# Where the first x tiles are split and where the last y is waited for, at the seam of two stages

**Profiler page.** How to read it: one execution, slowest core, us unless ns; L and a number is a source line. 1 busy time by engine, 2 the same in 40 slices (tenths; PEclk the granted TensorE clock), 3 DMA queues, 4 the chain that set the end, 5 groups by cost and what they waited for, 6 DMA issues and landing times. The chain is left out here.

```text
span 920.3 us, 20206 instructions
## 1 busy us (share of the span) xinstructions
PE 845.6 (92%) x8578; PEld 734.1 (80%) x8578; DVE 546.6 (59%) x928; ACT 387.0 (42%) x668; POOL 192.8 (21%) x184
## 2 busy tenths in 40 slices
PE   1799999999999999769999999999769999999998
PEld 1698888888888889658888888888647888888886
DVE  6577867776777676565345354263497547374442
ACT  6755465547554564553132232141144334243321
POOL 2453424353336233031011010020170000000000
PEclk9999999999999999979999999999969999999999
DMA  9622323222312220031000000000000000000000
GB/s 234 235 59 76 81 61 80 95 61 63 77 54 51 66 74 7 6 133 69 1 1 0 0 0 0 0 1 1 1 1 1 34 1 35 35 1 35 1 35 34
DMA packets 17232, 41.34 MB, mean 45 GB/s; under 512 B 2688, under 2 KB 7424, under 8 KB 16000
## 3 DMA queue, kind: packets, MB, share of 16 engines
q1 hardware_dynamic: 17152, 40.17, 15.4%
HBM read 34.27 MB, written 4.72 MB: 42 GB/s over the span
## 5 line engine op out<-in xcount | busy, mean ns | idle before, releaser
L324 DVE TENSOR_TENSOR joined<-bank,level_mask 128x512 f16<-128x512 f32 x144 | 94.8, 693 | 59.6 <-PE bank L558 57.3
L461 ACT ACTIVATE inv<-bank 128x512 f16<-128x512 f32 x120 | 66.2, 595 | 58.8 <-PE bank L574 58.6
L231 POOL TENSOR_TENSOR ib<-neg_b,id 128x512 f16<-128x512 f32 x48 | 60.1, 1278 | 139.2 <-DVE neg_b L315 139.2
L465 ACT ACTIVATE inv_t<-bank 128x512 f16<-128x512 f32 x144 | 79.0, 614 | 0.0
L1235 ACT ACTIVATE kr<-bank 128x512 f32<-128x512 f32 x48 | 28.4, 594 | 96.5 <-PE bank L733 96.5
L1325 DVE TENSOR_TENSOR sq<-kr 128x512 f32<-128x512 f32 x48 | 35.3, 738 | 52.4 <-ACT kr L1235 52.2
L731 PE MATMUL bank<-w_in_hi,x_tile_hi 128*128 128x512 f32 x144 | 57.7, 401 | 9.1 <-DVE x_tile_lo L982 9.1
L972 POOL TENSOR_TENSOR rstd<-vareps,neg_half 128x1 f32<-128x1 f32 x24 | 23.7, 987 | 193.8 <-DVE vareps L994 193.8
L224 POOL TENSOR_TENSOR coef_upper<-upper,coef_neg 128x512 f32<-128x512 f32 x48 | 49.5, 1062 | 59.3 <-DVE coef_neg L308 59.3
L955 ACT ACTIVATE gT_hi<-bank 128x512 fp32r<-128x512 f32 x24 | 13.9, 597 | 108.0 <-PE bank L869 108.0
L731 PE MATMUL bank<-k_hi,w_v_hi 128*128 128x512 f32 x144 | 56.3, 391 | 1.3 <-DVE k_lo L1330 0.7
(11 more groups left out here) (162 smaller groups left out, 2136.5 us busy)
## 6 DMA issues: line engine op xcount, KB each, us to landing
kq<-in_kq SPq DMA_DIRECT2D x24, 384.0 KB, 6.1
k_row<-in_k_row SPq DMA_DIRECT2D x12, 512.0 KB, 3.4
k_all<-in_k_tok SPq DMA_DIRECT2D x4, 1152.0 KB, 6.0
v_row<-in_v_row SPq DMA_DIRECT2D x12, 384.0 KB, 3.6
out_dram<-o_sb SPq DMA_DIRECT2D x6, 768.0 KB, 3.3
raw<-in_w_sg SPq DMA_DIRECT2D x1, 2304.0 KB, 19.3
raw<-in_w_in SPq DMA_DIRECT2D x1, 1536.0 KB, 14.0
raw<-in_w_k SPq DMA_DIRECT2D x1, 1536.0 KB, 6.3
```

The source lines that it names most:

```text
L231: nc.gpsimd.tensor_tensor(ib16[:, lane, half(e), :], neg_b[q % 2][:, lane, half(e), :], id32[:].unsqueeze(1).to_broadcast([P, 4, P]), ALU. ...
L324: nc.vector.tensor_tensor(blocks(joined[lv][:, lane], lv, 0), packed(bank_a[lane], lv), mask, ALU.mult).then_inc(join_ready[lane], 1)
L461: nc.scalar.activation(blocks(inv[:, lane], lv, 0), packed(bank_a[lane], lv), ACT.Copy).then_inc(inv_ready[lane], 1)
L465: nc.scalar.activation(blocks(inv_t[:, lane], lv, 1), packed(bank_b[lane], lv), ACT.Copy).then_inc(invt_ready[lane], 1)
```

**Timings so far.**

| what | value |
|---|---|
| time, median of 3 (lowest, highest) | 922.2 us (922.0, 929.75) |
| profiled execution's own time | 922.12 us |
| its span | 920.3 us |
| mean granted TensorE clock | 0.985 |
| TensorE busy | 845.6 us (92%) |
| VectorE busy | 546.6 us (59%) |
| ScalarE busy | 387.0 us (42%) |
| GpSimd busy | 192.8 us (21%) |

**Computes.**

```python
def reference(q, k, v, beta, moe, moe2):
    # 1. attention with a delta rule: per batch (4) and head (8, of 48), over 768 tokens
    y[:, :, t] = einsum('bhd,bhde->bhe', q[:, :, t], state)
    v_old = einsum('bhde,bhd->bhe', state, k_n[:, :, t])
    state = state + beta_t * einsum('bhd,bhe->bhde', k_n[:, :, t], v[:, :, t] - v_old)
    # 2. spatial stage, x = y as (4, 768, 384)
    h = gelu(x @ w_in)                      # 384 -> 1024
    u, v = h[..., :512], h[..., 512:]
    v_n = layer_norm(v) * g_ln
    v_s = einsum('ts,bsd->btd', w_sg, v_n) + b_sg[None, :, None]
    x = x + (u * v_s) @ w_out               # 512 -> 384
    # 3. channel mix
    k = relu(xk @ w_k); r = sigmoid(xr @ w_r)   # xk, xr: x mixed with the token before
    return r * (k * k @ w_v)
```

**Modification.** The copies of the first two x tiles into their high parts (ScalarE) and the differences that make the low parts (VectorE) move from the spatial block's beginning into attention's last step. Their buffers lie where `ib16` and `inv` of attention were, which now stand first. The differences of `w_in` move from the end of VectorE's program into the last step, between its updates and its reads of the scores. The wait for the last y's stores is no longer at the end of the queue engine's program in attention; ScalarE waits for it before the x tiles of the next batch. `y_last` and the semaphores move to the storage that outlives the block.

```diff
@@ attention, sync
                 store_y(i)
-            sp.wait_ge(y_stored, NST * NS)
+            assert NST * NS == keep["n_stores"]
@@ attention, vector
+            def weights_low(c):
+                w_hi, w_lo = keep["w_in"]
+                dve.wait_ge(in_hi, c + 1)
+                nc.vector.tensor_tensor(w_lo[:, c, :], weights[0][0][:, c, :], w_hi[:, c, :].bitcast(fp32), ALU.subtract)
+
+            def tile_low(t):
+                x_hi, x_lo = keep["x_tile"]
+                dve.wait_ge(keep["x_hi"], t + 1)
+                nc.vector.tensor_tensor(x_lo[:, t], xT[:, :, 1 + t * P:1 + (t + 1) * P], x_hi[:, t].bitcast(fp32),
+                                        ALU.subtract).then_inc(keep["x_lo"], 1)
...
                     update(i, 1)
+                if not prepare:
+                    weights_low(0)
...
                     if advance and lv == 2:
                         read_scores(i, 0)
+                        if not prepare:
+                            weights_low(1)
                     if advance and lv == 3:
                         read_scores(i, 1)
+                        if not prepare:
+                            weights_low(2)
+                            tile_low(0)
+                            tile_low(1)
...
             step(NS - 1, prepare=False)
-            w_hi, w_lo = keep["w_in"]
-            for c in range(n.KT):
-                dve.wait_ge(in_hi, c + 1)
-                nc.vector.tensor_tensor(w_lo[:, c, :], weights[0][0][:, c, :], w_hi[:, c, :].bitcast(fp32), ALU.subtract)
@@ attention, scalar
             for c in range(n.KT):
                 nc.scalar.activation(keep["w_in"][0][:, c, :], weights[0][0][:, c, :], ACT.Copy).then_inc(in_hi, 1)
+            for t in range(2):
+                nc.scalar.activation(keep["x_tile"][0][:, t], xT[:, :, 1 + t * P:1 + (t + 1) * P], ACT.Copy).then_inc(keep["x_hi"], 1)
             for lane in LANES:
                 read_y(NS - 1, lane)
@@ spatial, scalar
-            x_part(0, 0)
-            x_part(0, 1)
...
                     if i == HT and not isinstance(b, int):
+                        act.wait_ge(keep["y_stored"], keep["n_stores"])
                         x_part(b + 1, 0)
                         x_part(b + 1, 1)
```

More of the change, by code:

```diff
@@ L47, in sb @@
             return ctx.enter_context(nc.sbuf_tensor(name, shape, dt))
+        ib16 = sb("ib16", [P, NLANE, n.H, P], fp16)
+        inv = sb("inv", [P, NLANE, n.H, P], fp16)
         level_mask = sb("level_mask", [P, NL, HD], fp16)
@@ L66, in attention @@
         neg_b = [sb(f"neg_b{i}", [P, NLANE, n.H, P]) for i in range(2)]
-        ib16 = sb("ib16", [P, NLANE, n.H, P], fp16)
-        inv = sb("inv", [P, NLANE, n.H, P], fp16)
         inv_t = sb("inv_t", [P, NLANE, n.H, P], fp16)
@@ L78, in attention @@
         state = sb("state", [P, NLANE, n.NP, P])
-        y_last = sb("y_last", [P, NLANE, P])
+        y_last = keep["y_last"]
         kq_in = [sem("kq_in_even"), sem("kq_in_odd")]
@@ L98, in attention @@
         scores_done, scores_ready = lane_sems("scores_done"), lane_sems("scores_ready")
-        y_done, y_read, y_stored = lane_sems("y_done"), lane_sems("y_read"), sem("y_stored")
+        y_done, y_read, y_stored = lane_sems("y_done"), lane_sems("y_read"), keep["y_stored"]
         in_hi = sem("in_hi")
@@ L790, in parts @@
             return sb(name + "_hi", shape, fp32r), sb(name + "_lo", shape, fp32r)
+        sb("place_of_x_tile", [P, 4, n.KT, P])
+        x_tile = keep["x_tile"]
         w_in, w_sg, w_out = keep["w_in"], parts("w_sg", [P, n.CH, n.S]), parts("w_out", [P, n.FT, n.DM])
-        x_tile = parts("x_tile", [P, 2, n.KT, P])
         u = sb("u", [P, n.CH, n.FH])
@@ L804, in spatial @@
         out_in, out_hi, out_lo = sem("out_in"), sem("out_hi"), sem("out_lo")
-        x_hi, x_lo, half_ok = sem("x_hi"), sem("x_lo"), sem("half_ok")
+        x_hi, x_lo, half_ok = keep["x_hi"], keep["x_lo"], sem("half_ok")
         h_done, h_read, s_done, s_read = sem("h_done"), sem("h_read"), sem("s_done"), sem("s_read")
@@ L1418, in build @@
         keep = {
-            "raw": raw, "raw_at": raw_at, "g": sb("g", [P, n.FH]), "b_sg": sb("b_sg", [P, n.CH]), "mu": sb("mu", [P, 2, n.KT]),
+            "raw": raw, "raw_at": raw_at, "g": sb("g", [P, n.FH]), "b_sg": sb("b_sg", [P, n.CH]), "y_last": sb("y_last", [P, 2, P]), "mu": sb("mu", [P, 2, n.KT]),
             "id32": sb("id32", [P, P]), "xT": sb("xT", [P, n.KT, n.B * (n.S + 1)]),
             "weights_in": ctx.enter_context(nc.semaphore("weights_in")),
+            "y_stored": ctx.enter_context(nc.semaphore("y_stored")), "n_stores": 16 * 2 * (n.NP - 1) * n.B // 2 * n.CH,
+            "x_hi": ctx.enter_context(nc.semaphore("x_hi")), "x_lo": ctx.enter_context(nc.semaphore("x_lo")),
             "late_in": ctx.enter_context(nc.semaphore("late_in")),
@@ L1444, in build @@
                                                     offset=at + j * 4 * n.KT * n.F) for j, part in enumerate(("hi", "lo"))]
+            x_at = (nc.sbuf_base + 31) // 32 * 32
+            keep["x_tile"] = [nc.alloc_sbuf_tensor_at(f"x_tile_{part}", [P, 2, n.KT, P], mybir.dt.float32r,
+                                                      offset=x_at + j * 8 * n.KT * P) for j, part in enumerate(("hi", "lo"))]
             attention(nc, n, dram, keep, bank, weights)
```

**Outcome.** Run time stayed within half a per cent, down by 0.41%.

| | kernel before | changed kernel |
|---|---|---|
| median of 12 executions | 923.52 us | 920.62 us |
| lowest, highest | 922.0, 929.78 us | 919.08, 921.97 us |
| profiled execution, its span | 922.12, 920.3 us | 920.93, 919.1 us |

The ratio is 0.9959, with a 95% interval of 0.9939 to 0.9978: 2.0 to 5.6 us faster. The forecast started from the median of the first three executions, 922.2 us; over 12 the same kernel has 923.52.

What follows compares the result with a forecast made beforehand. The seam between attention and the spatial stage, where TensorE idles 7.5 us, was taken as held by the queue engine, then the first tile's split. Removing 1.2 + 1.2 = 2.4 us from 922.2 gave 919.8 us, range 916.9 to 922.0.

Steps and rivals of the forecast that it cites:

- within 1%: Whole kernel: time changes by no more than 1% either way, chance 0.95; faster by over 1% 0.02, slower 0.03.
- its two terms: Seam between attention and spatial stage: 1.2 us wait removed plus 1.2 us split of first x tile, 2.4 us.
- the whole 1.2 us of the wait: Attention's end, queue engine: the change removes the 1.2 us wait for the stores' landing; the six issues stay.
- the step that failed: Spatial stage's start: the first x tile's split, 1.2 us, leaves the first matmul's path; TensorE starts near 394.05.
- I expect the gain to be kept: Stage after the seam: it runs on the same supply of tiles, so the 2.4 us gain stays.
- The clock: Hole at the seam: about 5 us should still drop the clock; if not, about 2.75 us more return, giving 917.
- The slower rival: Attention's end, VectorE: two differences delay score reads 1.16 us each, clock costs 2.75 us: 924.9 us; no separate chance given.

**Why the prediction was right.**

The predicted time was 919.8 us (range 916.9 to 922.0), a gain of 2.4 us within 1%; 920.62 us was measured, and the lowest times of the two kernels are 2.9 us apart (922.0 and 919.08). The forecast was "within 1%", and the measured ratio is 0.9959. That 2.4 us came near 2.9 is in part luck: one of its two terms is right in kind and a little too large, the other was worth a third of its price where it was put, and most of the gain arose at a place that the prediction did not name.

**Main cause.** The spatial stage's third x tile reaches TensorE 2.9 us earlier, counted from ScalarE's last copy of y: at +16.86 us instead of +19.74. 0.98 us of it is the wait for the landing of the last stores, taken out of the way: with that wait moved alone, the block opened 0.99 us and the third tile came 0.98 us earlier, and the lowest time fell from 921.92 to 920.91 us. The other 1.89 us are VectorE's: with the tiles split early and the wait left in place, opening to third tile took 12.08 us instead of 13.97, and the lowest time was 920.05 us.

**What the wait was worth.** The prediction took the whole 1.2 us of the wait in the row; the block opened 0.99 us earlier, in the change and with the wait moved alone. From the end of the last issue to the opening it was 1.67 us with the wait (393.53 to 395.20) and 0.68 us without (393.60 to 394.28), where 1.67 less 1.2 would be 0.47.

**The first matmul: the step that failed.** The prediction added the split of the first tile, 1.2 us, and set TensorE's start at 394.05. It started at 395.14. TensorE starts 0.86 us behind ScalarE in the new block (0.77 to 0.78 in four other executions with the tiles split early) even with nothing to wait for; before, that lay hidden under the 1.26 us of splitting. So taking the split away brought the first matmul 0.4 us and not 1.2, and with the wait it gained 1.4 us, counted from the last copy of y, not 2.4.

**"I expect the gain to be kept": right in sign, wrong in mechanism.** The prediction let the rest of the stage follow the first matmul. The gain at the first matmul is not what counts, since TensorE waited 1.64 us for the third tile before and waits 1.34 us for it now. VectorE is last there. It has two tile differences (1.03 us) less in front of its w_sg work, and starts that work 0.84 us sooner after the opening (0.87 instead of 1.71 us).

GpSimd's 4.1 us instruction on w_out begins 6.7 us after the opening in both kernels, since it stands behind a load that is issued when the block opens. Before, it caught VectorE in the last w_sg difference (4.27 us instead of 0.95), with the layer norm still to do behind it, and the third tile's first matmul came 3.19 us behind GpSimd's end (405.98 and 409.17 us). Now it catches VectorE at the centring, the next tile's difference follows at once, and the matmul comes 1.25 us behind GpSimd's end (405.11 and 406.36 us). With that GpSimd instruction replaced by a fill that reads nothing, VectorE's centring went from 2.99 to 0.74 us, the six differences of the kernel before from 9.89 to 6.57 us, and TensorE's wait for the third tile vanished.

The Trainium skill, page "SBUF — State Buffer", section "SBUF: two separate sides", describes such a case: VectorE with two inputs in SBUF and a GpSimd operation that reads SBUF share a pair of ports, "an exclusive lock, not a bandwidth split". The traces agree: the 2.99 us instruction ends at 405.65, half a microsecond behind GpSimd's end at 405.11. The 1.89 us cast ahead of it, which also reads SBUF, stretched one w_sg difference from 0.95 to 2.2 us in both kernels, and the 1.4 us fill, which only writes, stretched none.

**The clock: priced, but at the wrong place.** The prediction held 2.75 us ready should the clock stay up. It fell, as forecast, yet matmuls ran at half clock for 3.1 us instead of 5.5. That gave nothing, since TensorE only waited the longer for the third tile: with the wait moved alone, 4.1 us at half clock went with a wait of 2.39 us, where the kernel before had 5.5 and 1.64. The stretch from opening to third tile was 12.08 us in four executions (the change twice, the tiles early alone, one store in place of six) although the clock rose after different times and in one was still full at 395 to 397 us, and it was 13.97 and 13.98 us in these two, whose tiles are split late. Only with GpSimd's instruction out of the way did the clock count at this seam.

**The slower rival.** The prediction's way to 924.9 us was that two w_in differences ahead of the score reads push them by 1.16 us each. They fit into gaps: VectorE's second update starts at 381.85 us before and 381.92 after, its second reading of scores at 386.49 and 386.56 us, 4.64 us apart in both.

**What remains open.** Of the measured 0.9959, 0.3% (2.9 of 922) is the seam. The rest lies within the interval (0.9939 to 0.9978), and how often the executions met the clock's dips elsewhere is enough for it: the kernel before had 5 of 12 executions above 926 us, the change none of 12. In a second comparison the change had 3 of 10 in its own upper group (923.7 to 923.9 us), the kernel before 4 of 19 above 926, and the ratio was 0.9973. What decides in which execution the clock dips was not tried.

**What to carry to other kernels.**

A hole at a seam is not worth its own length: look for the first place behind it where TensorE waits again, and ask which engine's chain ends there, since work taken off that engine (two small tile differences here) was worth more (1.89 us) than the wait on the path (0.98 us). Large GpSimd operations on SBUF at the start of a stage should be looked up beside VectorE's: one of 4.1 us held a VectorE instruction of 0.74 us for 2.99, and moving VectorE's order so that less work lay behind the hold gave the larger part of this gain. If the times of one kernel fall into groups, compare stretches between fixed instructions and the lowest times: here medians of ten showed 0.2 and 0.5 us where those showed 1.0 and 1.9.

**What the runs showed of the hardware that was not expected.**

- The landing of the stores cost 1.2 us in the waits view, but their six issues cost more: 3.76 us of the queue engine. With one store left and five left out, the block opened 3.18 us sooner and the lowest time fell to 916.01 us.
- The same program shows the clock at 1.00 over 40 to 60 us in one execution and 0.83 in another, and attention ends 4.4 us later. Near the end of the spatial stage a dip (0.74 over 655 to 660 us) goes with a loss of 1.6 us in the first trace of the change and is missing in that of the kernel before. The Trainium skill, page "TensorE: Matmul & The Clock Gate", section "Part 1: The HAM clock gate", says that the chip watches TensorE's activity on a clock of its own, which does not start with the kernel, so that the same kernel meets the change of level at different places; the traces agree in that the place varied between executions of the same program.
- Half clock behind a hole cost nothing where VectorE ended last: 12.08 us from opening to third tile in four executions of different clocks.
- A VectorE instruction held by GpSimd ends a little less than its own length behind GpSimd's end: 0.8 us for the w_sg differences of 0.95 us (401.72 after 400.92 in the change, 406.80 after 405.98 in the kernel before), 0.54 us for the centring of 0.74 us.
